# Masking inside the gates' column product from the fifth tile on, with GpSimd's tile operations tied to VectorE's position and scores that wait for keys and queries alone

## The diff under test

From chunk 2 on (the fifth tile), the exponent's column product and its mask product are replaced by two products that each cover half of a tile's 128 columns for the four heads of a bank. The mask sits in partitions 64 to 127 of `gc_parts`, which gets a third plane, and of `selx`, whose lower half is filled from `late_b`. GpSimd makes the masks and clears the fourth buffer of keys and queries, work that ScalarE had in part. In the tiles' loop GpSimd waits for VectorE's `xn` of two tiles back, and it makes `gc_left` ahead of `qg` and `gc_parts` one tile later. The semaphore of a tile's loads is split in two: keys with queries, and natural keys with values; the scores wait for the first. In the experts' first step, the copies of one projection come before the other work of ScalarE and VectorE. Declarations of semaphores are left out below.

```diff
@@ -78,6 +78,7 @@
+        late_b = sb("late_b", [P, HALF], BF16)
@@ -142,7 +143,7 @@
-        gc_parts = tok_reg("gc_parts", [P, 2, S], BF16)
+        gc_parts = tok_reg("gc_parts", [P, 3, S], BF16)
@@ -492,7 +496,7 @@
-        DMAS_TILE = 4
+        DMAS_TILE = 2
@@ -590,13 +594,13 @@
                     lo = HALF * half
-                    sp.dma_start(kq[r][lo:lo + HD, :, :, :], k_q[n, half]).then_inc(tile_in[r], 16)
+                    sp.dma_start(kq[r][lo:lo + HD, :, :, :], k_q[n, half]).then_inc(kq_in[r], 16)
...
                 n = seq[t]
-                sp.dma_start(knat[r][:, 0:H * HD], kn[n]).then_inc(tile_in[r], 16)
-                sp.dma_start(vone[r][:, 0:H * HD1], v1[n]).then_inc(tile_in[r], 16)
+                sp.dma_start(knat[r][:, 0:H * HD], kn[n]).then_inc(kv_in[r], 16)
+                sp.dma_start(vone[r][:, 0:H * HD1], v1[n]).then_inc(kv_in[r], 16)
@@ -650,6 +654,10 @@
+            nc.gpsimd.memset(late_b[:, :], 0.0).then_inc(late_ok, 1)
+            pool.wait_ge(late_ok, 1)
+            nc.gpsimd.affine_select(out=late_b[:, :], in_=late_b[:, :], compare_op=ALU.is_gt, fill=NEG, base=HALF,
+                                    pattern=[[1, HALF]], channel_multiplier=-1).then_inc(late_ok, 1)
@@ -659,7 +667,7 @@
-            nc.gpsimd.memset(gc_parts[:, :, 0:P], 0.0).then_inc(parts_zero, 1)
+            nc.gpsimd.memset(gc_parts[:, 0:2, 0:P], 0.0).then_inc(parts_zero, 1)
@@ -675,13 +683,28 @@
-                pool.wait_ge(parts_rest, 1)
-                nc.gpsimd.tensor_tensor(gc_parts[0:GR, :, cols], gc_left[:, :, cols], gc_cut[:, :, cols], ALU.add)\
+                nc.gpsimd.tensor_tensor(gc_parts[0:GR, 0:2, cols], gc_left[:, :, cols], gc_cut[:, :, cols], ALU.add)\
...
-
-            nc.gpsimd.tensor_copy(ident_r[:, :], ident[:, :]).then_inc(consts, 1)
+                if part > 1:
+                    nc.gpsimd.tensor_tensor(gc_parts[0:GR, 2, cols], gc_left[:, 1, cols], gc_cut[:, 1, cols], ALU.add)\
+                        .then_inc(plane_ok, 1)
+
+            nc.gpsimd.memset(gc_parts[:, 0:2, P:2 * P], 0.0).then_inc(parts_zero, 1)
+            pool.wait_ge(parts_zero, 2)
...
+            nc.gpsimd.memset(kq[3][:, :, :, :], 0.0).then_inc(kq_zero[3], 1)
+            nc.gpsimd.memset(gc_parts[:, :, 2 * P:S], 0.0).then_inc(mask_ok, 1)
+            masks = [gc_parts[HALF:P, 1 + k_, 2 * P:S].rearrange("p (c t) -> p c t", t=P) for k_ in range(2)]
+            pool.wait_ge(mask_ok, 1)
+            nc.gpsimd.memset(masks[0][:, :, HALF:P], 1.0).then_inc(mask_ok, 1)
+            nc.gpsimd.affine_select(out=masks[0][:, :, 0:HALF], in_=masks[0][:, :, 0:HALF], compare_op=ALU.not_equal,
+                                    fill=1.0, base=-1, pattern=[[0, CHUNKS - 2], [1, HALF]],
+                                    channel_multiplier=-1).then_inc(mask_ok, 1)
+            nc.gpsimd.affine_select(out=masks[1], in_=masks[1], compare_op=ALU.not_equal, fill=1.0, base=-HALF - 1,
+                                    pattern=[[0, CHUNKS - 2], [1, P]], channel_multiplier=-1).then_inc(mask_ok, 1)
+            pool.wait_ge(mask_ok, 4)
+            nc.gpsimd.tensor_copy(ident_r[:, :], ident[:, :]).then_inc(consts, 1)
@@ -691,12 +714,16 @@
                         pool.wait_ge(w_in_lo_ok, LO_AT[t - 1] + 1)
+                    if t in SECOND_CUT:
+                        gate_left(SECOND_CUT[t])
+                    if t - 1 in SECOND_CUT:
+                        gate_parts(SECOND_CUT[t - 1])
+                    if 3 <= t < NS:
+                        pool.wait_ge(xn_ok, t - 2)
                     after_read(pool, ("egrow", t))
-                    pool.wait_ge(tile_in[t % RA], 16 * DMAS_TILE * (t // RA + 1))
+                    pool.wait_ge(kq_in[t % RA], 16 * DMAS_TILE * (t // RA + 1))
                     after_pe(pool, ("cell", t - 2))
                     nc.gpsimd.tensor_tensor(qg[t % 2][:, :, :], kq[t % RA][:, 1, :, :], eg[t % 2][:, :, :], ALU.mult).then_inc(qg_ok, 1)
-                if t in SECOND_CUT:
-                    gate_left(SECOND_CUT[t])
                 if B <= t < NS:
@@ -704,8 +731,6 @@
                         .then_inc(decayed, 1)
-                if t in SECOND_CUT:
-                    gate_parts(SECOND_CUT[t])
@@ -751,11 +776,16 @@
             act.wait_ge(sel_ok, 4)
+            act.wait_ge(late_ok, 2)
             for b in range(B):
                 heads = slice(b * H, (b + 1) * H)
-                nc.scalar.activation(selx[:, b * H * P:(b + 1) * H * P].rearrange("p (a h t) -> p a h t", a=PAIRS, h=2),
-                                     sel[:, heads].rearrange("p (h a) -> p a h", h=2).unsqueeze(3)
-                                     .to_broadcast([P, PAIRS, 2, P]), ACT.Copy).then_inc(selx_ok, 1)
+                own = selx[:, b * H * P:(b + 1) * H * P]
+                nc.scalar.activation(own[0:HALF, :].rearrange("p (a h t) -> p a h t", a=PAIRS, h=2),
+                                     sel[0:HALF, heads].rearrange("p (h a) -> p a h", h=2).unsqueeze(3)
+                                     .to_broadcast([HALF, PAIRS, 2, P]), ACT.Copy).then_inc(selx_ok, 1)
+                nc.scalar.activation(own[HALF:P, :].rearrange("p (x t) -> p x t", t=HALF),
+                                     late_b[HALF:P, :].unsqueeze(1).to_broadcast([HALF, 2 * H, HALF]), ACT.Copy)\
+                    .then_inc(selx_ok, 1)
@@ -827,10 +857,7 @@
-            for r in (2, 3):
-                kq_clear(r)
-            nc.scalar.activation(gc_parts[:, :, P:S], warm[:, 1:2].unsqueeze(2).to_broadcast([P, 2, S - P]), ACT.Copy)\
-                .then_inc(parts_rest, 1)
+            kq_clear(2)
             decay(0)
@@ -933,10 +960,12 @@
                 if u_ == 0:
+                    for key in AHEAD[1:]:
+                        qk_hi(key)
                     gate_exp(0)
...
                     prT_evac(u_)
-                    for key in (AHEAD[1:] if u_ == 0 else []) + fill[u_]:
+                    for key in fill[u_]:
                         (qk_hi if key[0] == "qkproj" else v_evac)(key)
@@ -1062,7 +1091,7 @@
                 dve.wait_ge(parts_zero, 1)
-                nc.vector.scalar_tensor_tensor(gc_parts[0:GR, :, cols], cut, block2[:, :], left, ALU.mult, ALU.add)\
+                nc.vector.scalar_tensor_tensor(gc_parts[0:GR, 0:2, cols], cut, block2[:, :], left, ALU.mult, ALU.add)\
                     .then_inc(parts_ok, 1)
@@ -1084,7 +1113,7 @@
-                dve.wait_ge(tile_in[t % RA], 16 * DMAS_TILE * (t // RA + 1))
+                dve.wait_ge(kv_in[t % RA], 16 * DMAS_TILE * (t // RA + 1))
                 if t >= 2:
@@ -1329,9 +1358,12 @@
                     y_lo((u_ - 3) // 2)
+                if u_ == 0:
+                    for key in AHEAD[1:]:
+                        qk_lo(key)
                 if u_ + 2 < NU:
                     softmax_max(u_ + 2)
-                for key in (AHEAD[1:] if u_ == 0 else []) + fill.get(u_, []):
+                for key in fill.get(u_, []):
                     if key[0] == "qkproj":
@@ -1422,7 +1454,7 @@
                 ps = claim(("scores", t))
-                pe.wait_ge(tile_in[t % RA], 16 * DMAS_TILE * (t // RA + 1))
+                pe.wait_ge(kq_in[t % RA], 16 * DMAS_TILE * (t // RA + 1))
                 for a in range(PAIRS):
@@ -1449,6 +1481,7 @@
                 after_read(pe, ("scores", t))
+                pe.wait_ge(kv_in[t % RA], 16 * DMAS_TILE * (t // RA + 1))
                 for half in range(2):
@@ -1483,15 +1516,25 @@
                 b, c = seq[t] // CHUNKS, seq[t] % CHUNKS
                 cols = slice(c * P, (c + 1) * P)
                 ps = expo_slot(t, claim(("expo", t)))
-                pe.wait_ge(selx_ok, b + 1)
+                pe.wait_ge(selx_ok, 2 * (b + 1))
                 pe.wait_ge(parts_ok, c + 1)
+                if c > 1:
+                    pe.wait_ge(plane_ok, c - 1)
                 for j in range(2):
                     bank = slice(512 * j, 512 * (j + 1))
                     heads = selx[:, b * H * P:(b + 1) * H * P].rearrange("p (a h t) -> p a h t", a=PAIRS, h=2)
-                    nc.tensor.matmul(ps[:, bank], gc_parts[:, 1, cols], heads[:, :, j, :],
-                                     start=True, stop=False, skip_group_check=True)
-                    nc.tensor.matmul(ps[:, bank], causal_b[:, :], ident_b[:, :].unsqueeze(1).to_broadcast([P, PAIRS, P]),
-                                     start=False, stop=False, skip_group_check=True)
+                    if c < 2:
+                        nc.tensor.matmul(ps[:, bank], gc_parts[:, 1, cols], heads[:, :, j, :],
+                                         start=True, stop=False, skip_group_check=True)
+                        nc.tensor.matmul(ps[:, bank], causal_b[:, :],
+                                         ident_b[:, :].unsqueeze(1).to_broadcast([P, PAIRS, P]),
+                                         start=False, stop=False, skip_group_check=True)
+                    else:
+                        for k_ in range(2):
```

(11 more changed lines are left out.)

## The computation

```python
for t in range(S):
    m_new = np.maximum(f_gate[:, :, t] + m, i_gate[:, :, t])
    f_stab = np.exp(f_gate[:, :, t] + m - m_new)
    i_stab = np.exp(i_gate[:, :, t] - m_new)
    m = m_new
    C = f_stab[:, :, None, None] * C + i_stab[:, :, None, None] * np.einsum('bhd,bhe->bhde', vt, kt)
    n = f_stab[:, :, None] * n + i_stab[:, :, None] * kt
    h_tilde = np.einsum('bhde,bhe->bhd', C, qt)
    denom = np.maximum(np.abs(np.einsum('bhd,bhd->bh', n, qt)[:, :, None]), 1.0)
    y[:, :, t] = o * h_tilde / denom
# then the experts: masked softmax attention, two of four experts by gate
# then the mixer: u = x + h, out = u + relu(u @ w_ch1) @ w_ch2
```

## Baseline

| what | before |
|---|---|
| median of 3 runs | 352.32 us |
| the profiled execution's own time | 352.09 us |
| its span | 350.3 us |
| busy: TensorE, VectorE, ScalarE, GpSimd | 341.5, 195.4, 166.9, 62.3 us |
| granted TensorE clock, mean | 1.00 |
| TensorE's share of the chain that ended last | 88% |

### Profiler output for the unedited kernel

One profiled execution on the slowest core, in us unless ns is written; L12 is line 12 of the kernel. 1 busy time (PEld: TensorE's weight loads), 2 busy tenths in 40 slices (PEclk: granted clock), 3 DMA queues, 4 the chain that ended last, 5 costly groups with the idle time before them and its releaser, 6 DMA issues.

```text
span 350.3 us, 7515 instructions
## 1 busy us (share of the span) xinstructions
PE 341.5 (97%) x2900; PEld 301.8 (86%) x2900; DVE 195.4 (56%) x450; ACT 166.9 (48%) x380; POOL 62.3 (18%) x81
## 2 busy tenths in 40 slices
PE   7999999999899999999999999999999999999996
PEld 3788888899789889888889998898989999898986
DVE  7689998867995886877964446221213112141213
ACT  8566768556687776666674366321212121111210
POOL 2265444121012222000014435110000000000000
PEclk9999999999999999999999999999999999999999
DMA  6968536100221420140003414100002000020002
GB/s 168 280 209 256 184 94 161 50 0 2 45 92 46 98 87 0 30 107 4 2 2 82 132 43 117 35 2 0 0 2 75 2 0 0 2 75 0 2 0 75
DMA packets 12322, 22.38 MB, mean 64 GB/s; under 512 B 1408, under 2 KB 8672, under 8 KB 12288
## 3 DMA queue, kind: packets, MB, share of 16 engines
q1 hardware_dynamic: 12288, 21.92, 21.7%
HBM read 17.59 MB, written 1.97 MB: 56 GB/s over the span
## 4 chain that ended last, share of the span: by engine, by line
PE 88%; DVE 4%; ACT 3%; DMA 2%; issue 2%; SPq 1%; POOL 0%; DVEq 0%; POOLq 0%; ACTq 0%
PE psS L1695 18%; PE psB L1402 17%; PE psBcell L1402 15%; PE psS L1402 8%; PE psBcell L1455 4%; PE psS L1429 3%; PE psBcell L1614 3%; PE psBcell L1597 3%; PE psB L1614 2%; PE psB L1597 2%; PE psBcell L1447 2%; PE psS L1491 1%; PE psS L1498 1%; PE psS L1493 1%; DMA vone<-in_v 1%
## 5 line engine op out<-in xcount | busy, mean ns | idle before, releaser
L1695 PE MATMUL psS<-w_ch_hi,rT_lo 128*128 128x320 f32 x144 | 44.5, 309 | 0.0
L1695 PE MATMUL psS<-w_ch_lo,rT_hi 128*128 128x320 f32 x144 | 44.4, 309 | 0.0
L1695 PE MATMUL psS<-w_ch_hi,rT_hi 128*128 128x320 f32 x144 | 44.3, 308 | 0.0
L1389 DVE SCALAR_TENSOR_TENSOR rT_lo<-psB,rT_hi 128x512 fp32r<-128x512 f32 x18 | 12.4, 692 | 51.3 <-ACT rT_hi L993 51.3
L1389 DVE SCALAR_TENSOR_TENSOR rT_lo<-psBcell,rT_hi 128x512 fp32r<-128x512 f32 x18 | 12.4, 692 | 45.4 <-ACT rT_hi L993 45.4
L993 ACT ACTIVATE rT_hi<-psB 128x512 fp32r<-128x512 f32 x18 | 10.8, 600 | 52.0 <-PE psB L1402 52.0
L892 ACT ACTIVATE pr<-psS,negmax 128x768 f32<-128x768 f32 (+5 forms) x48 | 30.1, 638 | 10.0 <-issue 5.3
L993 ACT ACTIVATE rT_hi<-psBcell 128x512 fp32r<-128x512 f32 x18 | 10.8, 600 | 49.7 <-PE psBcell L1402 49.7
L643 POOL TENSOR_TENSOR w_ch_lo<-raw,w_ch_hi 128x640 fp32r<-128x640 f32 (+1 forms) x10 | 16.8, 1679 | 72.6 <-ACT w_ch_hi L736 72.5
L1402 PE MATMUL psS<-ks,qs 128*128 128x512 f32 (+3 forms) x128 | 29.3, 353 | 0.4 <-DVE qs L1166 0.4
L1252 DVE TENSOR_REDUCE negmax<-psS 128x1 f32<-128x768 f32 (+5 forms) x48 | 27.6, 617 | 2.5 <-PE psS L1587 2.5
(11 more groups left out here) (314 smaller groups left out, 872.7 us busy)
## 6 DMA issues: line engine op xcount, KB each, us to landing
kq<-in_k_q SPq DMA_DIRECT2D x24, 160.0 KB
ks<-ks SPq DMA_DIRECT2D x6, 384.0 KB, 4.4
vone<-in_v SPq DMA_DIRECT2D x12, 164.0 KB
knat<-in_kn SPq DMA_DIRECT2D x12, 160.0 KB
sig<-in_og SPq DMA_DIRECT2D x6, 320.0 KB, 6.4
raw<-in_w_ch SPq DMA_DIRECT2D x6, 320.0 KB, 3.0
out_x<-fin SPq DMA_DIRECT2D x12, 160.0 KB, 1.8
raw<-in_w_tok SPq DMA_DIRECT2D x4, 384.0 KB, 3.3
```

The source lines that it names most:

```text
L1389: nc.vector.scalar_tensor_tensor(rT[t % RR][1][:, :], ps[:, :], 0.0, as_f32(rT[t % RR][0][:, :]), ALU.max, ALU.subtract).then_inc(free(key ...
L1695: last = nc.tensor.matmul(ps[:, 512 * (a % 2):512 * (a % 2) + D], lw, rw, start=(mm == 0 and j == 0), stop=(mm == CM - 1 and j == 2))
```

## Timing with the edit

The kernel now needs 0.8% less time.

| what | before | after |
|---|---|---|
| median | 352.31 us (4 runs) | 349.36 us (4 runs, 349.28 to 349.51) |
| ratio, 95% interval | | 0.992, 0.9907 to 0.9932 |
| the profiled execution's own time, its span | 352.09, 350.3 us | 349.51, 347.7 us |
| busy: TensorE, VectorE, ScalarE, GpSimd | 341.5, 195.4, 166.9, 62.3 us | 339.3, 195.6, 167.1, 66.1 us |

The kernel is faster by 2.95 us, 0.8%. One of the four runs of the kernel before took 1166.85 us and stands apart from all others; the other three took 352.13 to 352.32. Beside the experiments the kernel before was run again: its median there is 352.14 us (16 runs), and 352.22 us (7 runs) beside the two of them without the wait for `xn` and without the selects. The ratios under the experiments compare with these runs.

The account below looks back on a forecast made before the run. The prediction took TensorE to set the recurrent stage's pace, VectorE close behind. Gains of 2.6 (mask products), 1.1 (first scores) and 0.4 us (projection copies) sum to 4.1, giving 348.2 us, range 346.2 to 351.4.

Parts of the forecast that it names:

- the main term: Recurrent stage, eight tiles from the fifth: half-width products save TensorE 3.4 us, less 0.8 for VectorE; 2.6 us remain.
- The 0.8 us for VectorE: Recurrent stage: deduction from the saved columns because VectorE, busy 9.99 of 10.99 us per two tiles, stands close behind TensorE.
- GpSimd's order: Tiles' loop: new order keeps GpSimd off VectorE's slowest stretches, an extra addition per chunk gives some back; counted as zero.
- The first scores: Start of the stage: scores waiting 1.3 us for the values' transfer would need keys and queries alone; 1.1 us gained.
- the set-up, counted as no loss: Ahead of the first tiles: set-up moved to GpSimd and doubled `selx` copies run beside TensorE's work; no loss.
- The moved projection copies: After the recurrent stage: reordered projection copy bears on TensorE's 0.9 us wait for `ks`; 0.4 us gained.
- The way to the other side: First tiles: GpSimd's set-up delays fourth tile's keys and first query products, VectorE holds the pace; 360.3 us; slower by over 2% 0.03.

## Looking back

### Why the prediction was right, and where it was not

**The outcome and its cause.** The kernel went from 352.31 to 349.36 us; 348.2 had been forecast. The main cause is the forecast one, together with a part that the forecast had put at nothing: in the eight tiles whose mask lies in the column product, TensorE runs half the columns in two products per bank. The stretch from the fourth to the twelfth tile's scores fell from 43.95 to 41.31 us, 2.64 us. With all other parts of the change but the old two products, the same stretch took 43.95 us again and the kernel 351.54 us, for 352.14 of the kernel before in the same rounds. With the new products and none of the other parts the kernel took 351.19 us. So the products alone gave 0.95 us and the rest alone 0.60, but both together 2.78: some 1.2 us come only when the columns are saved and GpSimd's operations are moved out of VectorE's way.

**The size of the main term came out, in part by luck.** The prediction put it at 3.4 us for the saved columns (0.43 us in each of eight tiles) less 0.8 for VectorE, 2.6 us. In the tiles where nothing else held TensorE, a step from one tile's scores to the next tile's took 5.09 us for 5.49, 0.40 us less; eight of these would be 3.2 us, and some 0.6 us were lost, most of it in one early step of 5.42 us. There `xn`, the tile's output as VectorE normalises it, ran beside a GpSimd addition and took 0.77 us for 0.49, and TensorE's state products began at 29.08 us, right behind the end of `xT_lo` at 29.03, which frees their PSUM buffer. The saved columns were rightly sized. The 0.8 us for VectorE was not: with the new products and GpSimd's old order the stretch gained 1.55 us, so 1.85 of the 3.4 us did not arrive, and the new order, counted as nothing, gave 1.09 back. The two errors cancel to 0.04 us of the 2.64.

**GpSimd's order was counted as zero, and that step failed.** By itself it is worth nothing, but once TensorE is shorter it decides the gain. With the mask in the product and GpSimd's old order, the stretch took 42.40 us, and TensorE sat idle for 1.06 us of it; the kernel took 350.29 us. So of the 2.64 us, 1.09 come only with the order. Within it the wait for VectorE's `xn` is indispensable: with the rest of the new order in place and that wait left out, `xn` took 1.49 us in the median for 0.49, the stretch 48.05 us and the kernel 356.04 us, slower than before. The wait moves GpSimd's long query product off `xn` and onto `prb`, which GpSimd did not slow: 1.22 us beside the whole of the query product, 1.21 in the kernel before. The prediction read VectorE's room as busy time, 9.99 of 10.99 us. That was the wrong measure: what TensorE feels is when VectorE frees a buffer, and one operation held up by GpSimd delays this while the busy share still leaves room.

**The first scores: 1.1 us forecast, nothing left.** Two terms were wrong. The first scores had waited 1.3 us for the values' transfer, and 1.1 of it were counted as gained once they wait for keys and queries alone. But they still wait for these to land:

```profile
7.51 0.97 PEld L1461 LDWEIGHTS psS<-kq 64*128 64x128 f32 x16 [0.52 <-DMA kq<-in_k_q]
```

In the profiles of six kernels with the split semaphore the first scores began at 7.05 to 7.59 us, in the two without at 8.03 and 8.30, and in the compared pair that gave 0.52 us. The earliest of the six, 7.05 us and 0.98 ahead, is the one without the mask's set-up; whether the set-up delays the landing is not shown. And the set-up, counted as no loss, took the 0.52 us back: from the first to the fourth scores, 12.84 us before became 13.48, and 13.47 with the new products and nothing else. With the mask's selects and a small memset left out it was 12.93 us, and the kernel took 348.84 us. These ran on GpSimd beside VectorE's gate operations (1.54 us for 0.91), on which ScalarE's cut of the gates and, in its order, the release of a PSUM buffer wait. With the set-up moved earlier the kernel took 349.37 us, no less. GpSimd's clearing then drew out VectorE's first gate operations, and the selects, begun at 11.37 us where about 10 had been meant, held up the second chunk's parts, so that the step that needs these grew by 0.93 us.

**The moved projection copies: 0.4 us forecast, nothing measured.** TensorE's wait of 0.9 us for `ks` vanished, and 1.3 us of waiting for `prT`, copied by the same VectorE a little later, stood where 0.2 us had been. The kernel after was 2.54 us ahead both ahead of these waits (80.23 for 82.77 us) and behind them (93.42 for 95.96 us). Between these two points the profiles of the two kernels with the copies at their old place took 13.19 and 13.18 us, and those of the six kernels with the copies moved 13.17 to 13.20.

**The way to the other side** that the prediction named, set-up in the way of the first tiles and VectorE holding the pace, was real in both halves. But the set-up delayed VectorE's gate operations, and not the fourth tile's keys as had been thought, and the wait for `xn` kept the second half out: without it the kernel took 356.04 us.

The terms of the mask, of GpSimd's order and of the set-up are shown by runs. What the split semaphore gives and that the moved copies give nothing rests on the traces, as neither was undone by itself.

### What to carry to other kernels

When the leading engine is shortened, the engine close behind it can decide how much arrives, as VectorE did here; look there for the moments at which it releases buffers, not for its busy share. Where VectorE and GpSimd slow each other, a wait that lets the patient GpSimd operation begin behind VectorE's urgent one can decide between a gain and a loss (349.36 or 356.04 us here), and it cost nothing in the kernel that did not need it (43.95 us of the stretch with and without it). Set-up on an idle engine is not free if it runs beside another engine's operations on the path.

### What the hardware showed

Operations of VectorE with both inputs in SBUF grew when they met a GpSimd addition or multiplication: `xn` from 0.49 to 2.10 us at worst (in the kernel without the wait), `vw` from 0.49 to 1.77 (in the kernel after). `prb`, which reads one input from PSUM, did not: in the kernel after it took 1.22 us at 39.19, all of it beside a query product of GpSimd (38.88 to 40.16), and 1.21 us in the median in the stretch of the kernel before. The Trainium skill, SBUF — State Buffer, section "Who interferes with whom", says that a VectorE instruction with two SBUF inputs contends with a GpSimd instruction that reads SBUF. The same page of the Trainium skill, section "Summary: rules for kernel authors", adds that the second of the two to issue blocks until the first has finished. The traces agree that `xn` and `vw` contend, with the numbers above; how long they were held goes beyond the second sentence.

A held operation could be passed over: `xn` began at 40.95 us beside a GpSimd addition that ended at 41.18, and still lasted until 42.75, past the end of the next GpSimd operation, which had started at 41.14 and ended at 42.40. Two GpSimd operations back to back held it through both. `vw` in the kernel after lasted from 18.84 to 20.61 us in the same way, beside GpSimd operations from 18.36 to 19.03 and from 19.00 to 20.26. The profile's spans on GpSimd are rough, so the overlap of the two is not sure to the hundredth.

GpSimd's memsets had no such effect on `vw`: it took 0.49 us at 15.41 beside a memset that ran from 14.60 to 15.98. But operations of VectorE with one input were drawn out by memsets: in the kernel with the set-up earlier `alog` took 0.90 us for 0.22 and ended at 5.27, beside a memset that ran from 4.24 to 5.19, and the cut of the gates 0.66 us for 0.29, ending at 6.73 beside a memset from 5.13 to 6.58. Between them, beside the second memset, a scan took 0.42 us and a further gate operation 0.28, what they take alone. So which operation of VectorE a memset holds depends on the operation; why is not shown.
